# Attention result stored transposed and carried by DMA into the MLP's layout, divided there; first mask rows on ScalarE's DMA queue

**Profile.** The page is one execution under the profiler, slowest core; times in us unless marked ns, Lnnn a source line. Parts: engine busy times, 40 slices in busy tenths (PEclk is TensorE's granted clock), DMA queues, the critical chain, the costliest instruction groups (busy, mean ns, idle before and its releaser), DMA issues.

```text
span 700.6 us, 12268 instructions
## 1 busy us (share of the span) xinstructions
PE 660.5 (94%) x3696; PEld 586.4 (84%) x3696; DVE 469.8 (67%) x941; ACT 347.5 (50%) x775; POOL 349.0 (50%) x336
## 2 busy tenths in 40 slices
PE   4699999999999999999999998899999989999997
PEld 1587888888788898999889997798999779989996
DVE  2589888888888894525556488665556897555634
ACT  1488888888888895421344243422223423332210
POOL 6578877777665514000002035475558755666630
PEclk7699999999999999999999999999999999999999
DMA  7433343444223100100000011031111113112102
GB/s 209 141 118 108 117 146 110 123 124 130 84 86 118 37 0 24 61 1 1 0 1 1 1 60 61 1 120 61 60 60 61 60 76 136 62 60 74 46 1 90
DMA packets 20757, 49.57 MB, mean 71 GB/s; under 512 B 3952, under 2 KB 7664, under 8 KB 20720
## 3 DMA queue, kind: packets, MB, share of 16 engines
q1 hardware_dynamic: 19376, 43.60, 19.0%
q0 software_dynamic: 1344, 5.51, 2.5%
HBM read 44.77 MB, written 3.15 MB: 68 GB/s over the span
## 4 chain that ended last, share of the span: by engine, by line
PE 80%; DVE 9%; issue 7%; SPq 2%; ACT 1%; DMA 1%; DVEq 0%; ACTq 0%
PE bank L595 19%; PE bank L597 18%; PE bank L596 18%; PE bank L631 7%; PE bank L613 4%; PE bank L643 3%; PE bank L614 3%; PE bank L645 3%; DVE negated L1173 2%; DVE PTl L1188 2%; PE bank L654 2%; PE bank L620 1%; DVE den L1203 1%; DVE BL L1303 1%; DMA KL<-bits 1%
## 5 line engine op out<-in xcount | busy, mean ns | idle before, releaser
L1173 DVE TENSOR_SCALAR_CACHE_REDUCE negated<-bank 128x768 bf16<-128x768 f32 x96 | 91.3, 951 | 39.9 <-PE bank L614 38.7
L947 ACT ACTIVATE PTh<-bank 128x384 fp32r<-128x384 f32 x192 | 85.9, 491 | 32.6 <-PE bank L631 32.2
L1188 DVE SCALAR_TENSOR_TENSOR PTl<-bank,PTh 128x384 fp32r<-128x384 f32 x192 | 97.4, 547 | 1.8 <-ACT PTh L947 1.7
L631 PE MATMUL bank<-cst,Pe 128*128 128x128 f32 x576 | 85.3, 280 | 12.0 <-DVE PTl L1188 12.0
L952 ACT ACTIVATE Pe<-bank,neg_max 128x768 f32<-128x768 f32 x96 | 86.9, 905 | 15.6 <-DVE negated L1173 15.0
L631 PEld LDWEIGHTS bank<-cst,Pe 128*128 128x128 f32 x576 | 65.7, 141 | 29.0 <-DVE PTl L1188 18.9
L595 PE MATMUL bank<-BH,W1H 128*128 128x384 f32 x224 | 77.4, 346 | 7.6 <-DVE U4s L1334 3.5
L595 PE MATMUL bank<-W2H,Hh 128*128 128x512 f32 x192 | 76.0, 396 | 1.3 <-DVE Hl L1340 1.0
L597 PE MATMUL bank<-BH,W1L 128*128 128x384 f32 x224 | 76.5, 341 | 0.0
L596 PE MATMUL bank<-BL,W1H 128*128 128x384 f32 x224 | 76.2, 340 | 0.0
L596 PE MATMUL bank<-W2L,Hh 128*128 128x512 f32 x192 | 75.8, 395 | 0.0
(11 more groups left out here) (148 smaller groups left out, 1586.7 us busy)
## 6 DMA issues: line engine op xcount, KB each, us to landing
w_pair<-w_ch SPq DMA_DIRECT2D x16, 1024.0 KB, 4.8
q_raw<-qqT SPq DMA_DIRECT2D x16, 384.0 KB, 3.4
k_raw<-kkT SPq DMA_DIRECT2D x16, 384.0 KB, 4.1
v_raw<-v SPq DMA_DIRECT2D x16, 192.0 KB, 2.4
out<-X SPq DMA_DIRECT2D x12, 256.0 KB, 2.0
qk_raw<-qqT SPq DMA_DIRECT2D x15, 192.0 KB, 3.2
qk_raw<-kkT SPq DMA_DIRECT2D x15, 192.0 KB, 3.1
w_raw<-w_spT POOLq DMA_DIRECT2D x6, 384.0 KB, 3.6
```

Source lines behind the costliest of these rows:

```text
L631: last = nc.tensor.transpose(bank[:, PT_BANK + j, r * P:(r + 1) * P], Pe[n % 2][:, k * P:(k + 1) * P], ident)
L947: nc.scalar.activation(dst, src, ACT.Copy).then_inc(done, 1)
L1173: nc.vector.tensor_scalar(halves(negated[:, :]), bank[:, 2 * (n % 2):2 * (n % 2) + 2, 0:C], -SCALE, NO_MATCH, ALU.mult, ALU.min, accum_out ...
L1188: nc.vector.scalar_tensor_tensor(out=PTl[m][part], in0=bank[:, PT_BANK + j, 0:C].rearrange("p (k q) -> p k q", k=HC), scalar=EVERY_KEY, in ...
```

**Old kernel.**

- time, median of 3 runs: 701.48 us (701.22 to 701.56)
- the profiled execution's own time; its span: 702.44 us; 700.6 us
- busy: PE, PEld, DVE, ACT, POOL: 660.5, 586.4, 469.8, 347.5, 349.0 us
- granted TensorE clock, mean: 0.981; 0.52 between 14 and 30 us
- window 120 to 180 us (attention), busy PE, DVE, ACT, POOL: 56.86, 52.58, 51.11, 47.44 us
- first scores matmul starts: 22.15 us, 7.8 us of waiting for the mask rows' DMA before it
- transposes of X: x48, 6.9 us busy
- one issue of a mask-row DMA on SyncE's queue: 0.71 us, eight for a head

**Computes.**

```python
def attn(q, k, v, proj):                     # 2 x 8 x 768 x 64
    bucket = lambda a: np.sum((a @ proj > 0) * 2 ** np.arange(6), axis=-1)
    mask = bucket(q)[..., :, None] == bucket(k)[..., None, :]
    s = np.where(mask, q @ k.swapaxes(2, 3) / 8, -1e9)
    a = np.exp(s - s.max(-1, keepdims=True))
    return (a / (a.sum(-1, keepdims=True) + 1e-9)) @ v

def mlp1(x, w_in, w_spatial, b_spatial, w_out):      # x: 2 x 768 x 512
    h = np.maximum(x @ w_in, 0)
    u, v = h[..., :512], h[..., 512:]
    v = (v - v.mean(-1)) / np.sqrt(v.var(-1) + 1e-6)
    return (u * (np.einsum('ts,bsd->btd', w_spatial, v) + b_spatial[None, :, None])) @ w_out

def mlp2(x, g_ln, w1, w2):
    n = (x - x.mean(-1)) / np.sqrt(x.var(-1) + 1e-6) * g_ln
    return x + np.maximum(n @ w1, 0) @ w2
```

**Patch.** The transposed product is copied by ScalarE into OT, and DMAs carry its high and low halves, per chunk of 384 tokens, into tiles with two heads' values on 128 partitions (`move`). The sums of a head are transposed to six rows (`turn_sums`), VectorE inverts them there, and DMAs write the row to DRAM and read it back onto 64 partitions (Rden). GpSimd adds the halves, multiplies by Rden and, for the first batch, splits into XTh and XTl (`complete`). The second batch is moved by four DMAs into Xlate and split later by ScalarE and VectorE. `turn`, `scale_o`, `sum_halves` and `x_transposes` are gone; the second copy of Q's high part (Q2) is made by DMA (`repeat_q`) and not by GpSimd; the weight pieces of the first MLP are split at every second head instead of every head. The first tile of the first MLP is multiplied before the last product with V. The first head's mask rows are issued by ScalarE, and 24 idle matmuls (`warm`) stand before the first scores instead of two times four. SyncE's loop is unrolled. The diff, cut to its core:

```diff
+            def move(hh, m):
+                p, side, cols = hh // 2, slice(hh % 2 * D, (hh % 2 + 1) * D), slice(m * C, (m + 1) * C)
+                sp.wait_ge(o_copied, 2 * hh + m + 1)
+                if p >= KD:
+                    sp.wait_ge(x_done, START + p - KD + 1)
+                if p >= KD + 2:
+                    sp.wait_ge(x_done, START + p - 1)
+                sp.dma_start(main_part(p)[side, cols], OT[m][0:D, :]).then_inc(moved[m], 16)
+                sp.dma_start(lesser_part(p)[side, cols], OT[m][D:P, :]).then_inc(moved[m], 16)
+            def rden_to_rows(hh):
+                sp.wait_ge(rden_done, hh + 2)
+                sp.dma_start(rden_rows[hh, :].rearrange("(t p) -> t p", t=T), rden[:, :]).then_inc(rden_out, 16)
+            def rden_to_all(hh):
+                p, side = hh // 2, slice(hh % 2 * D, (hh % 2 + 1) * D)
+                sp.wait_ge(rden_out, 16 * (hh + 2))
+                if p >= 2:
+                    sp.wait_ge(x_scaled, p - 1)
+                sp.dma_start(Rden[p % 2][side, :], rden_rows[hh:hh + 1, :].to_broadcast([D, S])).then_inc(rden_in[p % 2], 16)
+            def during(h):
+                if h > 0:
+                    move(h - 1, 0)
+                    rden_to_rows(h - 1)
+                    move(h - 1, 1)
+                    rden_to_all(h - 1)
+                if h + 3 < HEADS:
+                    load_qk(h + 3)
+                if h + 2 < HEADS:
+                    spread_rows(h + 2)
+                    repeat_q(h + 2)
+                    sp.wait_ge(head_split, PARTS * (h + 1))
+                    load_v(h + 2, h % 2)
+                if h + 3 < HEADS:
+                    sp.wait_ge(head_split, PARTS * (h + 1) + 4)
+                    load_head(h + 3, (h + 1) % 2)
...
+            sp.wait_ge(x_done, START + NP)
+            for k in range(KD):
+                sp.dma_start(Xlate[:, k, :], Xun[k][:, :]).then_inc(late_in, 16)
...
-            def sum_halves(hh, m):
-                b, h = hh // HB, hh % HB
-                pool.wait_ge(o_scaled, START + 2 * hh + m + 1)
-                passed(pool)
-                nc.gpsimd.tensor_tensor(X[:, b, HC * m:HC * (m + 1), h * D:(h + 1) * D],
-                                        On[:, :, 0:D], On[:, :, D:2 * D], ALU.add).then_inc(x_done, 1)
...
+            def complete(p):
+                big, small = main_part(p), lesser_part(p)
+                for m in range(2):
+                    pool.wait_ge(moved[m], 16 + 64 * (p + 1))
+                nc.gpsimd.tensor_tensor(small[:, :], small[:, :], big[:, :], ALU.add).then_inc(x_added, 1)
+                pool.wait_ge(x_added, p + 1)
+                pool.wait_ge(rden_in[p % 2], 32 * (p // 2 + 1))
+                if p < KD:
+                    nc.gpsimd.tensor_tensor(small[:, :], small[:, :], Rden[p % 2][:, :], ALU.mult).then_inc(x_scaled, 1)
+                    pool.wait_ge(x_scaled, p + 1)
+                    hi_of(XTh[0][:, p, :], small[:, :], xt_high)
+                    pool.wait_ge(xt_high, p + 1)
+                    lo_of(XTl[0][:, p, :], small[:, :], XTh[0][:, p, :], x_done)
+                else:
+                    nc.gpsimd.tensor_tensor(big[:, :], small[:, :], Rden[p % 2][:, :], ALU.mult).then_inc(x_scaled, 1)
+                    pool.wait_ge(x_scaled, p + 1)
+                    pool.sem_inc(x_done, 1)
+                pool.wait_ge(x_done, START + p + 1)
...
+                elif hh % 2:
+                    split_piece((hh - 3) // 2)
+                elif hh >= 4:
+                    complete((hh - 4) // 2)
...
+            def turn_sums(hh, s):
+                pe.wait_ge(rden_done, hh + 1)
+                nc.tensor.transpose(bank[0:T, HASH_BANK, SPARE:SPARE + P], sums[:, T * s:T * (s + 1)],
+                                    ident).then_inc(sums_turned, 1)
...
-            def turn(cc):
-                pe.wait_ge(o_copied, cc + 1)
-                for r in range(HC):
-                    last = nc.tensor.transpose(bank[:, MISC, r * P:(r + 1) * P], OTs[:, r * P:(r + 1) * P], ident)
-                last.then_inc(o_turned, 1)
...
-            def x_transposes(b, t):
-                if t >= HC:
-                    pe.wait_ge(xt_lo, T * b + t - HC + 1)
-                elif b > 0:
-                    pe.wait_ge(g_add, 2 * KU * b)
-                for k in range(KD):
-                    last = nc.tensor.transpose(bank[:, near(b) + t % HC, k * P:(k + 1) * P],
-                                               X[:, b, t, k * P:(k + 1) * P], ident)
-                last.then_inc(xt_tr, 1)
...
+                turn_sums(HEADS - 1, 1)
+                v_tile(0, 0)
                 last_times_v()
...
-            hash_planes(qk_raw, MISC)
-            warm(4)
+            hash_planes(qk_raw)
+            warm(24)
+            scores(0, 0)
             pe.wait_ge(bits_made, 1)
             pe.wait_ge(qk1_in, 32)
-            hash_planes(Pe[1], MISC)
-            warm(4)
-            scores(0, 0)
+            hash_planes(Pe[1])
             scores(1, 0)
...
-            def copy_o(cc, o_bank=O_BANK):
-                act.wait_ge(av_done, AV_START + cc + 1)
-                nc.scalar.activation(OTs[:, :], bank[:, o_bank, 0:C], ACT.Copy).then_inc(o_copied, 1)
-            def scale_o(cc, c):
-                act.wait_ge(x_done, START + cc)
-                act.wait_ge(rden_done, cc + 1)
-                act.wait_ge(o_turned, cc + 1)
-                for t in range(HC):
-                    last = nc.scalar.activation(On[:, t, :], bank[:, MISC, t * P:(t + 1) * P], ACT.Copy,
-                                                scale=rden[:, c % 2, t:t + 1])
-                last.then_inc(o_scaled, 1)
+            def copy_o(hh, m, o_bank=O_BANK):
+                act.wait_ge(av_done, 2 * hh + m + 1)
+                passed(act)
+                act.wait_ge(moved[m], 16 + 32 * hh)
+                nc.scalar.activation(OT[m][:, :], bank[:, o_bank, 0:C], ACT.Copy).then_inc(o_copied, 1)
...
+            act.wait_ge(rows_clear, 4)
+            act.wait_ge(bits_made, 1)
+            for g in range(G):
+                cols, at = slice(g * W, (g + 1) * W), g * QUAD
+                act.dma_start(f32(Q2[0][D:D + MASK, cols]), f32(bits[0][at:at + MASK, :])).then_inc(row_in[0], 16)
+                act.dma_start(f32(KL[0][D:D + MASK, cols]), f32(bits[0][at + MASK:at + 2 * MASK, :])).then_inc(row_in[0], 16)
+            act.wait_ge(q_in[0], 16)
+            rounded(Q2[0][0:D, :], q_raw[0][0:D, :], first_split)
             act.wait_ge(k_in[0], 16)
             rounded(KH[0][:, :], k_raw[0][:, :], first_k_hi)
             act.sem_inc(first_split, 1)
+            act.wait_ge(first_split, 1)
+            act.sem_inc(q2_in[0], 16)
...
+            def denominators(hh):
+                turned = bank[0:T, HASH_BANK, SPARE:SPARE + P]
+                dve.wait_ge(sums_turned, hh + 1)
+                passed(dve)
+                nc.vector.scalar_tensor_tensor(out=den_part[:, :], in0=turned, scalar=0.0, in1=den_eps[:, :],
+                                               op0=ALU.is_gt, op1=ALU.mult).then_inc(den_parted, 1)
+                dve.wait_ge(den_parted, hh + 1)
+                passed(dve)
+                nc.vector.scalar_tensor_tensor(out=den[:, :], in0=den_part[:, :], scalar=S * EVERY_KEY, in1=turned,
+                                               op0=ALU.max, op1=ALU.add).then_inc(den_done, 1)
+            def inverse(hh):
+                dve.wait_ge(den_done, hh + 1)
+                passed(dve)
+                dve.wait_ge(rden_out, 16 * (hh + 1))
+                nc.vector.reciprocal(rden[:, :], den[:, :]).then_inc(rden_done, 1)
...
-                nc.vector.tensor_tensor(XTl[b][:, :, tok], bank[:, near(b) + t % HC, :].rearrange("p (k q) -> p k q", k=KD),
-                                        f32(XTh[b][:, :, tok]), ALU.subtract).then_inc(xt_lo, 1)
+                nc.vector.tensor_tensor(XTl[b][:, :, tok], Xlate[:, :, tok], f32(XTh[b][:, :, tok]),
+                                        ALU.subtract).then_inc(xt_lo, 1)
```

More of the change, by code:

```diff
@@ L99, in bucket_attention_mlp_kernel, with put_xt @@
         w_raw = [put(f"w_raw{s}", [P, 1024], F32) for s in range(2)]
-        X = put("X", [P, B, T, DM], F32)
-        Y = X
+        base_x = cursor[0]
+        Y = put("Y", [P, B, T, DM], F32)
+        end_x = cursor[0]
+        XTh, XTl, Gh, Gl, Vh, Vf, Vl = ([] for _ in range(7))
+        def put_xt(b):
+            XTh.append(put(f"XTh{b}", [P, KD, S], F32R))
+            XTl.append(put(f"XTl{b}", [P, KD, S], F32R))
+        cursor[0] = base_x
+        put_xt(0)
+        assert cursor[0] <= end_x
+        cursor[0] = end_x
+        row = S * 4
+        Xun = []
+        for half, rows in ((0, (T - 2, T - 1)), (1, (T - 2, T - 1))):
+            for k in rows:
+                cursor[0] = base_wsp + (half * T + k) * row
+                Xun.append(put(f"Xun{len(Xun)}", [P, S], F32))
+        lesser = list(Xun)
+        for half in range(2):
```

(92 more changed lines are left out.)

224 lines of the change are left out of this document (88 added, 136 removed).

**Outcome.** Change in run time: +2.4%.

The changed kernel takes 716.9 us (median of 4 runs, 714.9 to 722.9) against 701.35 us for the kernel before: a ratio of 1.024, 95% interval 1.017 to 1.030. It is slower, where 671 us was forecast. The profiled execution took 715.25 us, its span is 713.5 us.

The account below looks back on a forecast made before the run. It took TensorE to hold the attention loop before and VectorE after, at about 14.0 us per head. Gains of 20 (heads), 6 (X transposes) and 5 us (start) sum to 31: 701.5 to 670.5, predicted 671 us, between 659 and 684.

Parts of the forecast that it names:

- work for DMA queues: Attention heads: the new transfers go to DMA queues and GpSimd, which are not on the path; no time added.
- 14.0 was forecast: Attention: VectorE then binds, six tiles near 2.09 us plus hashing and sums, about 14.0 us per head.
- its rival: Heads: SyncE's seven more issues or GpSimd's passes stretch a head to 16 us, ending near 706 us; chance of slower 0.05.
- 11 us saved elsewhere: Outside the heads: savings set against the 10 us that heads stretched to 16 us would add.
- a late weight split: Before the spatial product: in the slower case, weights split late help bring the kernel near 706 us.
- 5 us shorter: Start: the row DMA, issued from a second queue some 3 us earlier, frees the scores about 5 us sooner.
- TensorE first: Attention before the change: three nearly full engines hold the loop, TensorE foremost, at 15.34 us per head.
- The 20 us forecast from the heads: Attention: 15 heads, each 1.34 us shorter, give 20 us less.
- The 48 transposes of X: Change of stages: removing them, 0.17 us each, 8 us in all, of which 6 us counted as gain.
- the MLPs to stay as they are: MLPs after the attention: no change in time forecast.

Follow-up runs that it names:

- the old start: Reordered kernel with the first head's mask rows on SyncE, ScalarE splitting K first, second hash before first scores, idle matmuls two times four: 684.1 us.
- the start mended: Reordered kernel, narrow inverse; ScalarE splits K, then issues four row DMAs, SyncE the other four, third hash's loads before second head's rows: 686.1 us.

**Why the prediction was wrong.**

The forecast was 671 us; the kernel took 716.9 us against 701.35.

**The step that failed, and the main cause of the loss, is SyncE's queue.** The forecast put the new transfers down as work for DMA queues and so not on the path, and gave them no cost. But SyncE issues one after another and stands still at each wait. Each head gave it seven more issues beside thirteen, and two waits: for the inverse of the head's sums (33 us in all) and for the inverse's row to land in DRAM before it is read back (27 us). Behind these waits stood the load for the next head's hash, the mask rows and the copy of Q. In the heads TensorE waited 6.9 us for that load and 14.9 us for that copy, 21.8 us in all. A head grew from 15.4 to 16.3 us, where 14.0 was forecast. With the same issues in another order (the reordered kernel: the hash's load ahead of the wait for the inverse, the read-back behind the mask rows), both waits of TensorE are gone from the heads and the kernel took 692.5 us: 24.4 us came back without an instruction less. That it was the queue and not the amount of data is shown twice. The reordered kernel had the DMA engines busier (0.66 against 0.52 of the time between 80 and 200 us) and is faster; and leaving out four issues of 9 KB per head gave 32 us, some 25 of them behind the start. The waits also cost clock: after 3.56 us of waiting for the copy of Q TensorE was granted 0.50, its lower level of 1.2 GHz, and between 80 and 200 us the changed kernel had 0.97 on the mean, the reordered one 1.00. That is some 3.6 us of these 120, as an estimate (0.03 x 120), and part of the 24.4. The Trainium skill's page "DMA: Bandwidth & Descriptors" (section "Issuing engines are not separate DMA queues") says that issuing from several engines saves only the sequencer's time to start a DMA, usually small beside the DMA itself. In this case's traces that time is not small: 0.71 us per issue of 9 KB, and 12 us for the 20 issues of a head. No run here spread the issues of the heads behind the first over two engines.

**The forecast named this as its rival and gave it too little weight.** It put the head stretched by this queue at 16 us (16.3 measured), but still let 11 us saved elsewhere stand against it and so ended near 706 us (its terms give 700.5; the rest is a late weight split that it did not price), and it put the chance of a slower kernel at 0.05. The row for that was at hand: eight issues of 0.71 us a head and the loads beside them, with seven to come. The trace of after shows them as 12 us of issue and gaps on top, in a head that was to shrink to 14 us. Two waits do not fit into what is left.

**The start was forecast 5 us shorter and was longer.** The first head's mask rows were to be issued some 3 us earlier from ScalarE's queue. The last of them was issued 1.5 us earlier (15.62 instead of 17.15 us), and the first scores did come earlier (20.34 instead of 22.15 us), but the third head's hash (the multiplication that makes its sign bits) came 4.5 us later (33.3 instead of 28.8). ScalarE issued rows until 16.4 us before it split K, and the second hash, moved behind the first scores, held SyncE's queue until 22.97 us. With the old start put back, the reordered kernel fell from 692.5 to 684.1 us. This step looked at when the rows are issued, and not at what else the issuing engine and the queue behind had to do.

**What holds a head was seen in part.** The forecast put TensorE first and listed VectorE's two small operations on the sums (`den_part` and `den`) only as a part, with 0.56 us as the mean of both; that is `den` alone, `den_part` took 0.38. Left out of the kernel before, the turning transposes gave 5.9 us, the two small operations 17.2 us, both 22.8 us. The 20 us forecast from the heads were thus there in the old kernel, but mainly from VectorE: the sum was near by luck, not by its terms. In the changed kernel those two operations no longer stretch (0.27 us each), as said, but the reciprocal on 6 partitions x 128 costs 0.93 us. The undisturbed head of the reordered kernel came out at 14.4 us instead of 14.0: right in kind and 0.4 us per head too good. What fills the 0.4 us no run shows alone.

**The 48 transposes of X were forecast to give 6 us, and the MLPs to stay as they are.** From the last product with V to the end the kernel took 432.9 us before and 425.4 after (7.5 us less, 2.8 of it a tile moved forward), so 4.7 us net. In that stretch GpSimd now splits weight pieces beside VectorE's normalisation. With three of them filled with zeros instead, the reordered kernel took 687.7 instead of 692.5 us, so the forecast missed a cost of 4.8 us there. What the transposes alone were worth was not run.

**Together:** the idea is sound and its queue was not. With the queue reordered, the start mended, the inverse taken as 128 x 6 before its transpose, and the small operations' constant and intermediate value in PSUM, the kernel took 670.1 us, 0.957 of the kernel before (0.954 to 0.959). That this is near the forecast 671 us is chance: two of the four edits are no part of the change that was forecast.

**What to carry to other kernels.**

Before work is moved to DMAs, add up the issue times of the queue that will carry them and write down its waits in order: where the issues nearly fill the period (12 of 14.4 us here), no wait should stand in front of something urgent. Put loads that others need before waits for late results, and read-backs last. When an engine issues DMAs at the start, look at what it would have computed in that time.

**What the runs showed of the hardware.**

A small VectorE operation can last as long as a GpSimd operation beside it. With the inverse taken on 128 x 6 and both operands in SBUF, `den` took 0.77 us on the mean; one took 1.75 us and ended with GpSimd's operation of 1.82 us (156.63 and 156.60 us). With one operand in PSUM it took 0.165 us, and the kernel fell from 686.1 to 670.1 us by moving the constant and the intermediate value of `den_part` and `den` there alone. The Trainium skill's page "SBUF — State Buffer" (section "🔬 SBUF: two separate sides") states that a VectorE operation with two SBUF inputs (against a GpSimd operation that reads SBUF), or in a 2-port mode, and a GpSimd operation lock each other out for a whole instruction. The traces agree for two SBUF inputs, also in the MLP: `Vl`, with two SBUF operands, took 2.33 us instead of 0.69 where a GpSimd operation of 1.90 us had begun 0.13 us before it.

The reciprocal took 0.93 us on 6 partitions x 128 columns and 0.18 us on 128 x 6, so it goes by the columns. The other small operations took 0.27 us on 6 x 128, so the reciprocal is the one to keep narrow.

Taking one wait out of SyncE's order moved a part of the waiting to the next one: with each head divided by the inverse of the head before it, so that the wait for the row's landing in DRAM (27 us) was gone, the wait for the inverse grew by 14 us, and the changed kernel gained 10.2 us (706.7 instead of 716.9).
